# Finishing a dense layer token tile by token tile, and rounding the first expert's weights on ScalarE

## The edit

The last four steps (m = 44 to 47) run all of layer 1 first; layer 2 of these steps then runs one token tile after the other, so that each tile is complete, copied, transposed and sent through the logits while TensorE works on the next. The gates of these four steps get places of their own (slot 1 of the split inputs). The last chunk is routed as two phases of two tiles; the last one has its logits and ranks in another PSUM bank. The scatters of the second chunk (tiles 4 to 7) move from the steps of the third chunk to behind its last gate. For expert 0, the first half of its weights (both quarters of layer 1) is rounded by ScalarE from the raw rows, and VectorE makes both remainders; the casting transfers of these quarters are gone, those of the second half stay. GpSimd makes the remainders of the second half only after VectorE has finished the mixing weights.

```diff
+    FIRST_T = [CH * c for c in range(NCH)] + [NT - CH // 2]
+    TILES = [b - a for a, b in zip(FIRST_T, FIRST_T[1:] + [NT])]
+    NPH = len(TILES)
+    BY_TILE = NCH * NF - 4
+    END = FIRST_T[NPH - 2]
...
+        def gates(op, m):
+
+            if m < BY_TILE:
+                return op[:, m % 2, :]
+            return (xTh if op is gTh else xTl)[:, 1, m - BY_TILE, :]
...
-            for ch in range(1, NCH):
-                for f in range(F_XT, NF):
-                    glue(NF * ch + f)
-                    if f < F_XT + CH:
-                        scatter(CH * (ch - 1) + f - F_XT)
-                if ch + 1 < NCH:
-                    with pool.Fori(NF * (ch + 1), NF * (ch + 1) + F_XT) as m:
-                        glue(m)
+            for f in range(F_XT, NF):
+                glue(NF + f)
+                if f < F_XT + CH:
+                    scatter(f - F_XT)
+            with pool.Fori(2 * NF, NCH * NF - 1) as m:
+                glue(m)
...
             pool.wait_ge(s_h_ready, NCH * NF)
-            expert_hi(0, 0)
-            expert_hi(0, 1)
-            pool.wait_ge(s_end_done, CH)
+            glue(NCH * NF - 1)
+            for t in range(CH, 2 * CH):
+                scatter(t)
             expert_hi(0, 2)
             expert_hi(0, 3)
-            for t in range(CH * (NCH - 1), NT):
+            for t in range(2 * CH, NT):
                 scatter(t)
-            pool.wait_ge(s_first_lo, 1)
-            expert_rest(0, 1).then_inc(s_w1_ready, 1)
+            pool.wait_ge(s_mix_made, 1)
             expert_rest(0, 2)
             expert_rest(0, 3).then_inc(s_w2_ready, 1)
...
+            def first_hi(x):
+                act.wait_ge(raw_in[0][x], 16)
+                act.copy(w_hi[:, 0, x * QUARTER:(x + 1) * QUARTER],
+                         w_raw[:, 0, x * QUARTER:(x + 1) * QUARTER]).then_inc(s_first_hi, 1)
+
             end_copy(0)
+            r_copy(END)
+            first_hi(0)
+            r_copy(END + 1)
+            first_hi(1)
             end_copy(2)
-
-
-            for t in range(CH * (NCH - 1), NT):
-                r_copy(t)
-            softplus(NCH - 1)
-            act.wait_ge(s_diff_made, NCH)
+            softplus(NPH - 2)
+            r_copy(END + 2)
+            r_copy(END + 3)
+            softplus(NPH - 1)
+            act.wait_ge(s_diff_made, NPH)
             act.activation(e2[:], diff[:], ACT.Exp).then_inc(s_e2_made, 1)
...
-            dve.wait_ge(raw_in[0][0], 16)
-            dve.wait_ge(hi_in[0][0], 16)
-            first_rest(0, QUARTER).then_inc(s_first_lo, 1)
-            choose(NCH - 1)
-            one_hots(NCH - 1)
-            positions(NCH - 1)
+            end_copy(1)
+            for x in range(2):
+                dve.wait_ge(raw_in[0][x], 16)
+                dve.wait_ge(s_first_hi, x + 1)
+                last = first_rest(x * QUARTER, QUARTER)
+            last.then_inc(s_w1_ready, 1)
+            choose(NPH - 2)
+            one_hots(NPH - 2)
+            end_copy(3)
+            positions(NPH - 2)
+            choose(NPH - 1)
+            one_hots(NPH - 1)
+            positions(NPH - 1)
...
+            def layer2_end(x, tiles):
+                for m in tiles:
+                    pe.wait_ge(s_gt_lo, m + 1)
+                    layer2_tile(m, x)
+                if m == NCH * NF - 1:
+                    pe_last[0].then_inc(s_end_done, 1)
...
-                if m >= 2:
+                if 2 <= m < BY_TILE:
                     layer2(m - 2)
-            layer2(NCH * NF - 2)
-            layer2(NCH * NF - 1)
-
-
-            END = CH * (NCH - 1)
-            for x in range(CH - 1):
-                r_T(END + x)
-            r_logits(END)
-            r_T(NT - 1)
-            for x in range(1, CH):
-                r_logits(END + x)
-            ranks(NCH - 1)
+            layer2(BY_TILE - 2)
+            layer2(BY_TILE - 1)
+
+
+            tiles = range(BY_TILE, NCH * NF)
+            layer2_end(0, tiles)
+            layer2_end(1, tiles)
+            r_T(END)
+            layer2_end(2, tiles[:2])
+            r_T(END + 1)
+            r_logits(END)
+            layer2_end(2, tiles[2:])
+            r_logits(END + 1)
+            layer2_end(3, tiles[:2])
+            r_T(END + 2)
+            layer2_end(3, tiles[2:])
+            r_logits(END + 2)
+            ranks(NPH - 2)
+            r_T(END + 3)
+            r_logits(END + 3)
+            ranks(NPH - 1)
```

More of the change, by code:

```diff
@@ L178, in build_program @@
         slot_of = mem("r_slot", C_, F32)
-        x2T_end = nc.alloc_sbuf_tensor_at("x2_T_end", [P, CH, KC, P], F32,
-                                          offset=first + T_AT + 3 * KC * BANK * 4)
+        x2T_end = nc.alloc_sbuf_tensor_at("x2_T_end", [P, CH, KC, P], F32, offset=first + T_AT)
         mem, _ = region(T_AT, T_AT + 2 * KC * BANK * 4)
@@ L326, in build_program @@
         s_counted = sem("counted")
-        s_first_lo = sem("first_lo")
+        s_mix_made = sem("mix_made")
+        s_first_hi = sem("first_hi")
         s_done_zeroed = sem("done_zeroed")
@@ L364, in build_program, with phase_of, route_at, logits_of @@
         WARM = 60
-        logits = ps_o[:, 0:CH * 2 * NE].rearrange("p (t e) -> p t e", t=CH)
-        END_T = (ps_p, ps_b, ps_a, ps_p)
+        END_T = (ps_p, ps_a, ps_p, ps_a)
         block = ctx.enter_context(nc.Block())
+        def phase_of(t):
+            return max(c for c in range(NPH) if FIRST_T[c] <= t)
+        def gates(op, m):
+            if m < BY_TILE:
+                return op[:, m % 2, :]
+            return (xTh if op is gTh else xTl)[:, 1, m - BY_TILE, :]
+        def route_at(c):
+            return ps_b if c == NPH - 1 else ps_o
+        def logits_of(c):
+            return route_at(c)[:, 0:TILES[c] * 2 * NE].rearrange("p (t e) -> p t e", t=TILES[c])
         def due(g, ahead, *early):
@@ L643, in scatter @@
             def scatter(t):
-                pool.wait_ge(s_pos_made, t // CH + 1)
+                pool.wait_ge(s_pos_made, phase_of(t) + 1)
                 if t == 0:
@@ L677, in expert_rest @@
             def expert_rest(e, x):
-                pool.wait_ge(hi_in[e % 2][x], 16 * (e // 2 + 1))
+                casts = (e + 1) // 2 if x < 2 else e // 2 + 1
+                pool.wait_ge(hi_in[e % 2][x], 16 * casts)
                 pool.wait_ge(raw_in[e % 2][x], 16 * (e // 2 + 1))
@@ L822, in act_gate @@
                 act.wait_ge(s_gate_made, m + 1)
-                wait(act, s_l2_done, m - 1)
-                act.copy(gTh[:, m % 2, :], gate[:]).then_inc(s_gt_hi, 1)
+                if m < BY_TILE:
+                    wait(act, s_l2_done, m - 1)
+                act.copy(gates(gTh, m), gate[:]).then_inc(s_gt_hi, 1)
             def r_copy(t):
                 act.wait_ge(s_rt_ready, t + 1)
-                if t // CH < NCH - 1:
+                if t < END:
                     if t > 0:
@@ L832, in r_copy @@
                 else:
-                    to, ps = x2T_end[:, t % CH], END_T[t % CH]
+                    to, ps = x2T_end[:, t - END], END_T[t - END]
                 act.copy(to[:].rearrange("p c t -> p (c t)") if to is x2T else to.rearrange("p c t -> p (c t)"),
@@ L837, in softplus @@
             def softplus(c):
-                act.wait_ge(s_lg_ready, CH * (c + 1))
+                n = TILES[c]
+                act.wait_ge(s_lg_ready, FIRST_T[c] + n)
                 if c > 0:
                     act.wait_ge(s_diff_made, c)
-                act.activation(ez[:], logits[:, :, NE:], ACT.Exp).then_inc(s_exp_made, 1)
+                act.activation(ez[:, 0:n], logits_of(c)[:, :, NE:], ACT.Exp).then_inc(s_exp_made, 1)
                 act.wait_ge(s_exp_made, c + 1)
-                act.activation(nscale[:], ez[:], ACT.Ln, bias=1.0).then_inc(s_ln_made, 1)
+                act.activation(nscale[:, 0:n], ez[:, 0:n], ACT.Ln, bias=1.0).then_inc(s_ln_made, 1)
             def y_copy(ch):
@@ L1019, in gate_rest @@
                 dve.wait_ge(s_gt_hi, m + 1)
-                dve.tensor_tensor(gTl[:, m % 2, :], gate[:], gTh[:, m % 2, :].bitcast(F32), ALU.subtract).then_inc(s_gt_lo, 1)
+                dve.tensor_tensor(gates(gTl, m), gate[:], gates(gTh, m).bitcast(F32), ALU.subtract).then_inc(s_gt_lo, 1)
             def y_copy(ch):
@@ L1039, in choose @@
                 dve.wait_ge(s_ln_made, c + 1)
-                link(dve.tensor_tensor(nmul[:], nscale[:], noise_s[:, CH * c:CH * (c + 1), :], ALU.mult))
-                link(dve.tensor_tensor(noisy[:], nmul[:], logits[:, :, 0:NE], ALU.add))
-                for t in range(CH):
+                n, ts = TILES[c], slice(FIRST_T[c], FIRST_T[c] + TILES[c])
+                link(dve.tensor_tensor(nmul[:, 0:n], nscale[:, 0:n], noise_s[:, ts, :], ALU.mult))
+                link(dve.tensor_tensor(noisy[:, 0:n], nmul[:, 0:n], logits_of(c)[:, :, 0:NE], ALU.add))
+                for t in range(n):
                     last = dve.max(out=top8[:, t, :], in_=noisy[:, t, :])
@@ L1046, in one_hots @@
             def one_hots(c):
```

(98 more changed lines are left out.)

## The program it belongs to

```python
x = attention(q, k, v, proj)                      # 1536 tokens x 512
h = x @ w_in                                      # dense, 512 -> 2048
g = where(h >= 1, h, where(h <= -1, 0, (h + 1)**2 / 4))
x = g @ w_out                                     # dense, 2048 -> 512
logits = x @ w_gate
noisy = logits + log1p(exp(x @ w_noise)) * noise
top2 = argpartition(-noisy, 2, axis=1)[:, :2]     # 2 of 8 experts
top2_w = softmax(noisy[top2])
for e in range(8):
    for k in range(2):
        mask = top2[:, k] == e
        out[mask] += top2_w[mask, k, None] * (maximum(x[mask] @ w1[e], 0) @ w2[e])
```

## Where the time went without the edit

| | |
|---|---|
| time | 957.84 us, median of 3 (957.57 to 960.22) |
| profiled execution: its time, its span | 961.11 us, 959.3 us |
| TensorE (PE) busy | 900.4 us, 94% of the span |
| VectorE (DVE) busy | 361.8 us, 38% |
| ScalarE (ACT) busy | 338.5 us, 35% |
| GpSimd (POOL) busy | 365.9 us, 38% |
| chain that ended last, by engine | PE 87%, DMA 4%, POOL 3%, DVE 2%, issue 2%, ACT 1% |

### One profiled run, no edit

The page is one execution under the profiler, slowest core; times in us unless marked ns, Lnnn a source line. Parts: engine busy times, 40 slices in busy tenths (PEclk is TensorE's granted clock), DMA queues, the critical chain, the costliest instruction groups (busy, mean ns, idle before and its releaser), DMA issues.

```text
span 959.3 us, 12924 instructions
## 1 busy us (share of the span) xinstructions
PE 900.4 (94%) x4192; PEld 713.2 (74%) x4193; DVE 361.8 (38%) x618; ACT 338.5 (35%) x511; POOL 365.9 (38%) x265
## 2 busy tenths in 40 slices
PE   8999999999999999999999966999999999999960
PEld 6667676767668888878887855888888888888850
DVE  5666777786602233233323251222222222222234
ACT  3455555565444344334433320222222222222210
POOL 2013323210127622125222537800530755765555
PEclk9899999999999999999999978999999999999995
DMA  4235445431118999994000297711834879796658
GB/s 100 72 94 141 129 126 130 104 71 36 41 54 260 267 291 291 291 289 136 22 1 1 78 340 254 272 44 44 309 129 140 286 275 359 248 341 227 205 159 275
DMA packets 161710, 166.17 MB, mean 173 GB/s; under 512 B 47908, under 2 KB 117124, under 8 KB 161672
## 3 DMA queue, kind: packets, MB, share of 16 engines
q1 hardware_dynamic: 132856, 96.27, 33.6%
q0 software_dynamic: 19968, 54.53, 17.9%
q10 hardware_dynamic: 8848, 14.88, 4.5%
HBM read 110.45 MB, written 51.95 MB: 169 GB/s over the span
## 4 chain that ended last, share of the span: by engine, by line
PE 87%; DMA 4%; POOL 3%; DVE 2%; issue 2%; ACT 1%; POOLq 0%; ACTq 0%; DVEq 0%
PE ps_po L1466 15%; PE ps_scores L1442 15%; PE ps_po L1266 12%; PE ps_scores L1254 7%; PE ps_ab L1316 4%; PE ps_ab L1315 4%; PE ps_ab L1317 4%; PE ps_scores L1330 4%; PE ps_scores L1332 4%; PE ps_scores L1331 4%; PE ps_scores L1238 4%; PE ps_scores L1451 3%; PE ps_ab L1221 2%; DMA w_raw<-in_moe_w_dram 2%; PE ps_po L1429 1%
## 5 line engine op out<-in xcount | busy, mean ns | idle before, releaser
L586 POOL TENSOR_TENSOR w_lo<-w_raw,w_hi 128x2048 fp32r<-128x2048 f32 (+1 forms) x47 | 180.2, 3836 | 150.0 <-DMA w_hi<-in_moe_w_dram 49.7
L1266 PE MATMUL ps_po<-probs,v_sums 128*128 128x258 f32 (+1 forms) x384 | 141.2, 491 | 1.6 <-ACT o_sums L790 1.6
L641 POOL TENSOR_TENSOR h_gate<-h_quad,h_over 128x512 f32<-128x512 f32 x48 | 61.7, 1286 | 157.1 <-ACT h_quad L819 156.7
L960 DVE TENSOR_REDUCE row_max<-ps_scores 128x1 f32<-128x768 f32 x96 | 91.6, 956 | 66.7 <-PE ps_scores L1238 66.2
L1266 PEld LDWEIGHTS ps_po<-probs,v_sums 128*128 128x128 f32 x384 | 67.3, 191 | 60.2 <-issue 55.0
L1175 DVE TENSOR_SCALAR h_relu<-ps_scores 128x512 f32<-128x512 f32 x27 | 18.7, 692 | 243.3 <-PE ps_scores L1442 243.3
L778 ACT ACTIVATE probs<-ps_scores 128x768 f32<-128x768 f32 x96 | 77.7, 810 | 81.5 <-PE ps_scores L1254 81.5
L620 POOL TENSOR_TENSOR X_T<-o_sums,row_rinv 64x512 f32<-64x512 f32 (+1 forms) x32 | 33.3, 1060 | 149.8 <-DMA row_rinv<-rr_dram 149.7
L1466 PE MATMUL ps_po<-w_hi,h_T_hi 128*128 x216 | 87.2, 404 | 0.0
L1020 DVE TENSOR_TENSOR gT_lo<-h_gate,gT_hi 128x512 fp32r<-128x512 f32 x48 | 33.2, 693 | 141.7 <-ACT gT_hi L824 141.7
L1442 PE MATMUL ps_scores<-w_hi,x_T_hi 128*128 x216 | 84.9, 393 | 1.6 <-DVE x_T_lo L1170 1.6
(11 more groups left out here) (172 smaller groups left out, 1503.8 us busy)
## 6 DMA issues: line engine op xcount, KB each, us to landing
w_raw<-in_moe_w_dram SPq DMA_DIRECT2D x32, 1024.0 KB, 7.2
w_hi<-in_moe_w_dram POOLq DMA_DIRECT2D x32, 1024.0 KB, 7.5
rows_dram<-zero_row SPq DMA_DIRECT2D x1, 26624.0 KB, 96.2
done_dram<-zero_row SPq DMA_DIRECT2D x1, 7936.0 KB, 123.4
x_rows<-rows_dram ACTq DMA_DIRECT2D x29, 256.0 KB, 4.5
done_dram<-y_rows ACTq DMA_DIRECT2D x27, 256.0 KB, 2.1
w_hi<-in_moe_w_in_dram POOLq DMA_DIRECT2D x8, 512.0 KB, 4.4
w_raw<-in_moe_w_in_dram SPq DMA_DIRECT2D x8, 512.0 KB, 3.8
```

The lines of the kernel that those rows point to most:

```text
L586: return pool.tensor_tensor(w_lo[:, slot, bass.ds(at, n)], w_raw[:, slot, bass.ds(at, n)], w_hi[:, slot, bass.ds(at, n)].bitcast(F32), ALU ...
L960: dve.reduce_max(mx[:, h % 2, t:t + 1], s_bank(s), AX_X).then_inc(s_max_made, 1)
L1266: ins = pe.matmul(ps_po[:, at:end], VS[:, n % 2, c, :], Pf[:, g % 3, at:end], start=(c == 0), stop=(c == QT - 1))
```

## A guess before measuring

TensorE is busy almost throughout, so the first expert block's start, behind routing, scatters, landing and row load, sets the time. 3.9 us earlier plus half of 1.8 us make about 4.8 us off 957.84: 953.0 us, range 949.8 to 957.3.

## Timing with the edit

Change in run time: -0.55%.

The changed kernel took 954.9 us (median of 9 runs, 952.73 to 957.48) beside 960.15 us for the kernel before (9 runs, 957.57 to 963.04): a ratio of 0.9945, 95% interval 0.9933 to 0.9956, or 5.3 us of 960.15. The profiled execution took 957.48 us, the longest of the nine; its span is 955.7 us.

The account below looks back on a forecast made before the run.

Parts of the forecast that it names:

- sum of 4.8 us: Whole kernel: 3.9 us from the first layer's earlier start plus half of 1.8 us in its first 24 products.
- 3.9 us for the earlier start: First expert block: its first layer starts at 587.3 instead of 591.19, 3.9 us gained.
- 0.9 us for the clock: First layer's first 24 products: a shorter TensorE pause may give back half of 1.8 us.
- The first two tiles' positions at about 567, the last two at about 571, the last scatter at 576.3: Routing of the last four token tiles: first pair two us earlier, second before the fifth scatter; last scatter before at 578.44.
- The last scatter lands in the usual 3.1 us, because half of the casting transfers are gone and the raw loads start some 8 us earlier: Last scatter ahead of the first row load: lands in 3.1 us instead of 6.42 us, at 579.4.
- The warming transposes become the gate, since the block table comes some 2.3 us later: Ahead of the first block: 60 warming transposes, 8.38 us, end at 584.6, after the 583.1 that the landing would allow.
- Half of the 1.8 us that the first products lose to the clock comes back: First layer: first 24 products take 7.21 us, the next 5.44; a shorter pause may return half the 1.8 us.
- The way to the other side: waits at the last gate and between tiles lower the clock and the tile products take twice as long: Last tiles' products: TensorE waits some 2 us, clock falls to its lower level, about 962 us; chance of slower 0.10.

## Afterwards

### Why the prediction was right

The main cause: the sorted rows of the first expert block are complete sooner, so TensorE, which sets the time of all blocks behind it, starts them sooner and at its upper clock level. Counted from the dense layers in both traces, the first row load is issued 5.47 us earlier. 1.89 us of it come from the last scatter, which starts earlier because half of the last tiles are routed while TensorE still works; 3.58 us come from its landing, 2.84 us instead of 6.42 us. Not all of this reaches TensorE: 60 warming transposes, which fill its wait and whose result is not used, now end after the rows are there, and the first block's transposes start 2.87 us earlier. Another 2.15 us come from the clock, granted at 1.00 instead of 0.68 around the first block's start. So the second block's first layer starts 5.02 us earlier; measured was a gain of 5.3 us (ratio 0.9945, 0.9933 to 0.9956).

The mechanism is the one that the prediction gave, but its sum of 4.8 us came out this close partly by luck. It counted 3.9 us for the earlier start and 0.9 us for the clock; the traces have 2.87 us and 2.15 us. Two errors of about 1 us cancel.

Step by step, as the prediction put it:

- *The first two tiles' positions at about 567, the last two at about 571, the last scatter at 576.3.* The trace has 566.5, 572.7 and 576.80. The second pair came 1.7 us later than reckoned: the transposes of the last tile wait for a VectorE copy that stands behind the first pair's choice, and TensorE's granted clock had fallen to 0.62 and then 0.50 at 567 to 569, so that the last eight small products took 1.79 us. The fifth scatter waited 1.28 us for it.
- *The last scatter lands in the usual 3.1 us, because half of the casting transfers are gone and the raw loads start some 8 us earlier.* It took 2.84 us, and the raw loads started at 543.38 instead of 550.83. Either part alone did less. With the casting transfers put back, and the routing tile by tile and the early raw loads kept, landing took 6.77 us, the rows were complete 2.6 us earlier than in the kernel before, and the gain fell from 5.3 to 3.7 us (ratio 0.9961, 0.9945 to 0.9977; the two intervals just overlap). With those transfers gone but the old routing and the old late start, landing took 5.67 us, the rows were complete 1.2 us earlier, and the gain was 3.2 us (ratio 0.9967, 0.9955 to 0.9979). Both together made it 5.5 us. In time the two gains, 6.9 us in sum, can't be told from the 5.3 us of both. No run moved the raw loads alone, so their share is not shown apart from that of the routing.
- That other transfers hold the last scatter up is borne out by a kernel with the rounding alone whose remaining two casts went out behind the scatters: landing fell from 5.67 to 3.65 us, with the DMA engines busy to 0.08 just ahead of that scatter, at a time at which they had been busy to 0.99. It gained nothing: the scatter started 2.9 us later, the first row load, now beside those casts, rose from 2.59 to 6.75 us, and the kernel became 0.5% slower (ratio 1.0053, 1.0036 to 1.0069). Not told apart is whether a scatter waits for casts as what GpSimd issued ahead of it, or only because they use the same DMA engines; the row load, which ScalarE issues, was slowed by casts that GpSimd issued.
- The Trainium skill says, on the page "DMA: Bandwidth & Descriptors", section "Queues, rings and completion order", that all queues share the same engines and each engine takes packets from them in turn. The 6.75 us row load beside two casts, and 2.59 us without, agree with it.
- *The warming transposes become the gate, since the block table comes some 2.3 us later.* They did, and the table came later still: at 577.42 instead of 573.89, which is 3.28 us counted from the dense layers. This term is the one that was too small. The transposes that it releases end at 585.89, while the rows were there near 583.3, so 2.6 us of the 5.5 us (5.47 less 2.87) are given back there. With 36 of them instead of 60 the first block's transposes start 2.67 us earlier than in the changed kernel, its products stay at 5.74 us, and the kernel took 953.17 us, a ratio of 0.9928 (0.9915 to 0.9942). By the trace the filler was too long; the times alone, with intervals that overlap, do not show it.
- *Half of the 1.8 us that the first products lose to the clock comes back.* 1.46 us came back, 5.75 us instead of 7.21 us, and 0.69 us more in the transposes and the split ahead of them (1.99 us instead of 2.68 us), which the prediction had left as they were. Before, TensorE stood idle for 6.2 us ahead of the first transposes and its clock was down to 0.50, the lower level, when they began; in the changed kernel it had no such pause. The clock is not safe, though: with the casting transfers back and a pause as short (the transposes 0.2 us behind the warming, 1.54 us before the products), it fell once more and the products took 7.36 us. Why it fell there and not in the changed kernel stays open.
- *The way to the other side: waits at the last gate and between tiles lower the clock and the tile products take twice as long.* The waits came, 1.27 us for the last gate's remainder, 0.25 us and 0.68 us at the last tile, but the granted clock stayed at 1.00 until 567, behind the last product of the dense layers.
- The scatters of the second chunk, moved behind the last gate, did not matter as far as these runs can tell: with them back in place the ratio was 0.9942 (0.9927 to 0.9957).

Open is how much of the gain belongs to the rounding alone: its trace shows 1.35 us where its timed runs show 3.2 us (2.0 to 4.3). In that kernel VectorE's remainders also held the last scatter for 1 us, which they do not in the changed one.

### What to carry to other kernels

Where an engine waits for a chain of small work and transfers, look for what else the DMA engines carry just then: taking half of the casting loads away brought the rows 1.2 us forward, routing and raw loads that start earlier 2.6 us, and both together 5.5 us. Moving a transfer off one waited-for transfer can put it onto the next one, as the casts behind the scatters did: the row load went from 2.59 to 6.75 us. And when a chain is shortened, measure again the filler that brings TensorE's clock up during the wait: made for a longer wait, the 8.42 us of warming transposes ended 2.6 us after the rows were there.

### What was not expected of the hardware

In these traces a scatter that GpSimd starts while VectorE subtracts two large tensors in SBUF (128x2048) is held until that subtraction ends. With the rounding alone one scatter took 1.96 us instead of 0.97 us, and with the casts behind the scatters two took 2.40 and 1.90 us. VectorE's two subtractions ran there from 576.49 to 580.98, 2.29 us each, so the first ended near 578.78; the scatters ended at 579.63 and 581.83, 0.85 us behind the end of a subtraction. In the changed kernel it struck one scatter (2.15 us), and with the casting transfers back two (2.23 and 2.10 us), all of them off the path.

The Trainium skill says, on the page "SBUF — State Buffer", section "Who interferes with whom", that a VectorE instruction with two inputs in SBUF contends with a GpSimd instruction that reads SBUF, and that the ports they share are an exclusive lock. The scatter reads its row numbers from SBUF, and its 2.40 us agree with it. The same section also reports a probe in which such a two-input instruction did not stall a DMA, and infers why; these scatters were held, so for them the measurement decides.
